# A 64-row matmul made a 128-row one: the low part of the 64-token remainder in the token up projection and the spatial mix

### What is the reference?

```python
# attention: 8 heads of 64, softmax inside each chunk of 64 tokens -> x [8, 576, 512]
h = np.maximum(x.transpose(0, 2, 1) @ w_tok1, 0.0) @ w_tok2       # w_tok1 [576, 256]
u = x + h.transpose(0, 2, 1)
x2 = u + np.maximum(u @ w_ch1, 0.0) @ w_ch2                       # w_ch1 [512, 1536]
h = np.maximum(x2 @ w_in, 0.0)                                    # w_in [512, 1024]
u, v = h[..., :512], h[..., 512:]
v_n = (v - mu) / np.sqrt(var + 1e-06)
v_s = np.einsum('ts,bsd->btd', w_spatial, v_n) + b_spatial[None, :, None]   # w_spatial [576, 576]
out = (u * v_s) @ w_out
```

### Which lines change?

The second matmul of the remainder takes all 128 rows of both tiles, in both places. It so also adds activations low x weights low, which the kernel before left out. No tile, load, wait or order changes.

```diff
-                    last = nc.tensor.matmul(bank[:, :], t1rem_l[0:REM, cols], x_rem[0:REM, :], start=False, stop=True)
+                    last = nc.tensor.matmul(bank[:, :], t1rem_l[:, cols], x_rem[:, :], start=False, stop=True)
...
                         cs, ts = slice(m % KC * P, (m % KC + 1) * P), half(h)
-                        r = slice(bb * REM, (bb + 1) * REM)
                         for s in range(KS):
                             ops += three(nh[:, bb * KS + s, cs], nl[:, bb * KS + s, cs], wsh[:, s, ts], wsl[:, s, ts])
-                        ops += [(nrem[bb][:, cs], wsrem_h[:, ts]), (nrem[bb][r, cs], wsrem_l[r, ts])]
+                        ops += [(nrem[bb][:, cs], wsrem_h[:, ts]), (nrem[bb][:, cs], wsrem_l[:, ts])]
```

### What did one profiled run look like?

How to read it: one execution, slowest core, us unless ns; L and a number is a source line. 1 busy time by engine, 2 the same in 40 slices (tenths; PEclk the granted TensorE clock), 3 DMA queues, 4 the chain that set the end, 5 groups by cost and what they waited for, 6 DMA issues and landing times.

```text
span 1390.3 us, 26091 instructions
## 1 busy us (share of the span) xinstructions
PE 1375.2 (99%) x9485; PEld 1296.4 (93%) x9485; DVE 528.6 (38%) x1167; ACT 418.9 (30%) x843; POOL 64.1 (5%) x45
## 2 busy tenths in 40 slices
PE   9999999999999999999999999999999999999998
PEld 9999999999999999999999999998988988988987
DVE  3243244234234323414423432135552552453451
ACT  6532132123223213312322321124432432432321
POOL 3800000000000000000000000320000000000000
PEclk9999999999999999999999999999999999999999
DMA  9423022112202302211220200312201111021001
GB/s 260 109 52 66 21 41 51 29 39 55 46 23 53 66 21 41 50 30 39 56 46 22 52 20 20 108 46 88 69 31 38 44 54 38 0 83 53 1 0 69
DMA packets 183429, 70.57 MB, mean 51 GB/s; under 512 B 159184, under 2 KB 171088, under 8 KB 183312
## 3 DMA queue, kind: packets, MB, share of 16 engines
q1 hardware_dynamic: 183312, 68.98, 19.6%
HBM read 50.05 MB, written 18.87 MB: 50 GB/s over the span
## 4 chain that ended last, share of the span: by engine, by line
PE 98%; issue 1%; DMA 0%; ACT 0%; SPq 0%; DVE 0%; POOL 0%; POOLq 0%
PE bank L1053 32%; PE bank L1206 22%; PE bank L1188 22%; PE bank L1131 5%; PE bank L1115 4%; PE bank L1071 4%; PE bank L1144 3%; PE bank L1106 1%; PE bank L1079 1%; PE bank L1122 1%; PE bank L1225 1%; PE bank L1149 0%; DMA x2l_raw<-x_scratch 0%; PE bank L1148 0%; PE bank L1082 0%
## 5 line engine op out<-in xcount | busy, mean ns | idle before, releaser
L832 DVE SCALAR_TENSOR_TENSOR hidl<-bank,hidh 128x256 fp32r<-128x256 f32 (+1 forms) x192 | 88.0, 458 | 441.7 <-ACT hidh L649 441.7
L1206 PE MATMUL bank<-hidh,w2h 128*128 128x256 f32 (+1 forms) x768 | 238.6, 311 | 0.0
L1188 PE MATMUL bank<-uh,w1h 128*128 128x256 f32 (+1 forms) x768 | 228.3, 297 | 8.0 <-issue 8.0
L1188 PE MATMUL bank<-uh,w1l 128*128 128x256 f32 (+1 forms) x768 | 227.3, 296 | 0.0
L1188 PE MATMUL bank<-ul,w1h 128*128 128x256 f32 (+1 forms) x768 | 227.3, 296 | 0.0
L1206 PE MATMUL bank<-hidh,w2l 128*128 128x256 f32 (+1 forms) x768 | 227.0, 296 | 0.0
L1206 PE MATMUL bank<-hidl,w2h 128*128 128x256 f32 (+1 forms) x768 | 226.8, 295 | 0.0
L649 ACT ACTIVATE hidh<-bank 128x256 fp32r<-128x256 f32 (+1 forms) x192 | 78.9, 411 | 459.6 <-PE bank L1188 459.6
L1188 PEld LDWEIGHTS bank<-uh,w1h 128*128 128x128 f32 x768 | 145.8, 190 | 10.1 <-issue 9.6
L1206 PEld LDWEIGHTS bank<-hidh,w2h 128*128 128x128 f32 x768 | 145.4, 189 | 4.5 <-issue 3.4
L1188 PEld LDWEIGHTS bank<-ul,w1h 128*128 128x128 f32 x768 | 145.8, 190 | 0.0
(11 more groups left out here) (158 smaller groups left out, 2400.2 us busy)
## 6 DMA issues: line engine op xcount, KB each, us to landing
x2l_raw<-x_scratch SPq DMA_DIRECT2D x32, 256.0 KB, 4.5
out<-out_tile SPq DMA_DIRECT2D x32, 256.0 KB, 2.0
qn<-in_q SPq DMA_DIRECT2D x30, 256.0 KB, 3.2
vn<-in_v SPq DMA_DIRECT2D x30, 256.0 KB, 3.9
kn<-in_k SPq DMA_DIRECT2D x448, 16.0 KB, 1.7
x_scratch<-x_half SPq DMA_DIRECT2D x8, 640.0 KB, 4.2
x_scratch<-x_half SPq DMA_DIRECT2D x8, 512.0 KB, 3.3
w1l_raw<-in_moe_w_ch SPq DMA_DIRECT2D x6, 512.0 KB, 8.7
```

The costliest lines, as they stand in the source:

```text
L832: return nc.vector.scalar_tensor_tensor(lo, src, 0.0, hi.bitcast(F32), op0=ALU.max, op1=ALU.subtract)
L1188: last = nc.tensor.matmul(hid_bank[g % 2][:, 0:width(h)], w, x, start=(c == 0 and e == 0), stop=(c == KC - 1 and e == 2))
L1206: last = nc.tensor.matmul(acc_bank[c][:, 0:n], w, x, start=(f == 0 and e == 0), stop=(f == KF - 1 and e == len(ops) - 1))
```

### How long did it take before?

| what | value |
| --- | --- |
| median of 3 runs | 1390.78 us |
| lowest and highest run | 1389.92 and 1390.99 us |
| span of the profiled execution, first to last instruction | 1390.3 us |
| the profiled execution's own device time | not listed apart; the runs' median lies 0.5 us over the span |
| TensorE matmuls, busy | 1375.2 us (99%), 9485 records |
| DVE, ACT, POOL busy | 528.6, 418.9, 64.1 us |
| mean granted TensorE clock | 1.000 |

### Did it help?

Run time went down by 2.2%.

The kernel after takes 1359.49 us (median of 4 runs, 1359.22 to 1360.35); the kernel before, with one more run beside it, 1390.88 us (1389.92 to 1391.28). The ratio (the time after over the time before) is 0.9775, 95% interval 0.9763 to 0.9787: 31.4 us less. The forecast was 1359.7 us, in a range from 1357.8 to 1364.0.

The account below looks back on a forecast made before the run. The prediction took TensorE's queue to bound the kernel from end to end. Savings of 12.2 + 12.5 (spatial mix) + 6.4 (M) = 31.1 us, taken from 1390.8, gave 1359.7 us, range 1357.8 to 1364.0.

Parts of the forecast that it names:

- TensorE's queue sets the end: Whole kernel: TensorE is busy 1375.2 of 1390.3 us, so a microsecond saved in its queue is one of the result.
- Three long distances: Around each 64-row remainder matmul three start distances exceed pace, together by 0.38, 0.39 or 0.40 us; all would go.
- The cause is the passage between row counts: At the remainder matmuls: a fixed price for changing from 128 to 64 rows and back, hardly growing with columns.
- The widened matmul at the lower bound: Remainder matmuls widened to 128 rows run at usual pace (0.12, 0.146, 0.225 us); the added rows cost nothing.
- The cover of the vector engine: Spatial-mix jobs 9 to 12: DVE's lag grows from 2.2 to 3.7 us a pair, hidden by banks, 10.9 us of cover.
- ACT is just free in time for the second M result ahead of the loop: Ahead of the loop: ACT idled 0.81 us, M jobs end 0.80 us earlier; at worst 0.4 us isn't kept.
- Rival 1: At the remainder matmuls: row count isn't the cause, the long distances stay, time 1390.8 us; chance 0.03.
- rival 2: Spatial mix: DVE becomes the bound, 1370.8 us, or the third distance stays, 1367.7 us; chance 0.07 together.
- Rival 3: TensorE's clock: a denser engine is granted less clock in some stretch, giving 1422 us; chance 0.02.

Follow-up runs that it names:

- e12: Kernel before with three unread vector-engine reductions added per piece of x2: 1421.31 us, ratio 1.0218.
- e4: Kernel before, the two remainder matmuls put first and reversed in every second spatial-mix job, so 64-row ones stand together: 1378.11 us, ratio 0.9909.
- e5: Kernel before with the spatial mix's two remainder matmuls moved from a job's end to its middle, still 64 rows: 1390.54 us, ratio 0.9998.
- e3: Kernel before with the spatial mix's first remainder matmul also cut to 64 rows, so two 64-row matmuls stand together: 1390.63 us, ratio 0.9999.
- e9: Kernel after with the loop's attention-times-v job of the 64-token tile widened to 128 rows and 128 weight columns: 1363.13 us, ratio 0.9800.
- e8: Kernel after with the loop's attention-times-v job of the 64-token tile widened to 128 rows, keeping 64 weight columns: 1359.81 us, ratio 0.9777.
- e6: Kernel after with the widened second remainder matmul left out in M and the spatial mix: 1347.97 us, ratio 0.9690.
- e7: Kernel after with three unread vector-engine reductions added per piece of x2: 1398.87 us, ratio 1.0056.
- e10: Kernel after with the loop's four transposes of q's 64-token tile widened to 128 rows and 128 moving columns: 1358.81 us, ratio 0.9768.

### Why was the prediction right?

- *TensorE's queue sets the end.* Right. The gain in the queue, 31.1 us by the sum, came out as 31.4 in the medians. The profiled span fell by more, 1390.3 - 1357.4 = 32.9 us. Of the 1.8 us beside the sum the wait for the first x2 pieces at the start of phase 2 is 0.6 (it is gone in this execution), the loop's turns 0.2. Another 0.9 lies in the first 46 us of the kernel: from the first matmul to the first `up` matmul the profile takes 45.9 us before and 44.2 after, 1.7 less, of which the two M jobs ahead of the loop account for 0.8. Executions of one and the same work differ by that much there: e12, which has the same matmuls as the kernel before up to there, takes 45.0. The runs whose span is listed took about 1.8 us more than it (1359.22 against 1357.4 for the profiled one after), so the profiled execution of before, at 1390.3 us, was by estimate 1.2 us over its median. The forecast was taken from the median and not from this span, so it didn't suffer.
- *Three long distances, 0.38, 0.39 and 0.40 us a place, all of them gone.* Right at every place (the durations of all 80 widened matmuls), and right in its parts within the noise: 6.4 for M against 5.3 measured, 24.6 for the spatial mix against 25.0 in the medians and 24.7 in the traces.
- *The cause is the passage between row counts.* Right, by order alone (e4), by its place in the job (e5) and by its number (e3); the words need one repair. The price belongs to a change of the shape that the weights take of the array. For rows it is 0.19 us for each change (e3), the moving operand's rows always changing along with the weights'; for columns only the 0.09 us on the way in was isolated (e9 against e8). Why two distances grow and not one isn't shown. The Trainium skill's page "TensorEngine Tiling (Array Packing)", section "Key Properties", says that a changed tiling mode drains TensorE. A pause at each change agrees with that; no run here shows that a 64-row slice is such a mode, or that the pause is a drain.
- *The widened matmul at the lower bound, its added rows free.* Right: 11.5 us for 80 matmuls by e6, 12.1 by their columns.
- *The cover of the vector engine.* The outcome was right, no wait of PE, but in part by luck: the argument named the wrong cover. I looked at banks over the four jobs with a piece, and put the price of the cover's loss at 3.7 us a pair; the real limit lies further on, at the seventh output job's wait for gates, has 8.0 us of slack left, and once crossed costs its wait and a stretch at the lower clock besides.
- *ACT is just free in time for the second M result ahead of the loop.* Right: against the earlier trace rows, the same row of ACT's timeline in the kernel after is this one, with 0.23 us of idle time left of 0.81.

```profile
41.52 0.60 ACT L621 ACTIVATE mh<-bank 128x512 fp32r<-128x512 f32 x1 [0.23 <-PE bank L1149]
```

- *The rivals.* Rival 1 (row count isn't the cause) and rival 2 (DVE bound, or a third of the excess stays) would have shown distances and waits that aren't there. Rival 3 (clock) has no slice under nine tenths; e7 shows that what takes the clock here is TensorE standing idle, not its being denser.

### What carries over to other kernels?

Read TensorE by distances between starts, and look for weights of another shape (64 rows or 64 columns) among 128 x 128 ones: each change of rows between 128 and 64 cost 0.19 us here, twice for a narrow matmul that stands alone. Padding it to full rows with something harmless took the price away; setting two narrow ones side by side halved it. Padding columns is another matter: eight short products lost 0.52 us by it, since they went at nearly half the pace. And before a faster engine is called safe, follow the slowest queue beside it up to the last job that reads from it; the slack sits there, not at the first buffer.

### What did the runs show of the hardware?

- One change of shape makes two distances long, 0.09 us into it and 0.10 us behind its first matmul; two 64-row matmuls in a row each stand 0.21 to 0.22 us from their neighbours (e3, 256 columns).
- Going from weights of 128 columns to weights of 64 cost 0.09 us in front of the first, the moving operand being the same (e9 against e8). With 64 columns the row count (64 or 128) changed no distance at a job's ends by more than 0.01 us (e8).
- Behind the first `down` matmul that follows a float32 job of 128 x 128 weights 0.23 us stood, where the pace is 0.146 (e9, e10).
- Products of 64 columns in float32 took 1.08 us for sixteen records with 64 weight columns and 1.70 us with 128 (e9).
- TensorE's wait of 8.1 us took the granted clock to 0.52 on average over 10.2 us, and matmuls behind it started some 0.43 us apart in place of 0.225 (e7).
